# Exponentials of two of eight heads straight from the score accumulators in a fused attention and MLP kernel

### What is the reference?

```python
B, H, S, D = 4, 8, 768, 64
chunk, left_ctx, right_ctx = (32, 16, 8)
scale = 1.0 / np.sqrt(D)
for c in range(S // chunk):
    # k_full, v_full: 8 memory rows and the rows of the chunk with 16 to its left and 8 to its right
    scores = scale * np.matmul(q_c, k_full.transpose(0, 1, 3, 2))
    scores = scores - np.max(scores, axis=-1, keepdims=True)
    a = np.exp(scores)
    a = a / (np.sum(a, axis=-1, keepdims=True) + 1e-09)
    out[:, :, c_start:c_end] = np.matmul(a, v_full)
x = out.transpose(0, 2, 1, 3).reshape(B * S, H * D)
# then: h = x @ w_in; g = P(h) / Q(h); g @ w_out; and the second MLP
```

### What was edited?

VectorE centres six heads instead of eight. ScalarE takes the exponential of heads 6 and 7 from the PSUM banks, one instruction of 96 columns for each, with the negative maximum as its bias operand, and of the other six in place as before. The factor of 1/8, until now the exponential's scale, is applied when the turned q is copied. The negative maximum has two buffers, and TensorE waits for the exponential instead of the centring before it writes the banks again.

```diff
-    neg_max = small("neg_max", [P, H])
+    neg_max = small("neg_max", [P, 2, H])
...
-                nc.scalar.activation(qT[:, f, a, :], bank[7][:, 0:HALF], ACT.Copy).then_inc(turned_copied, 1)
+                nc.scalar.activation(qT[:, f, a, :], bank[7][:, 0:HALF], ACT.Copy, scale=float(D) ** -0.5).then_inc(turned_copied, 1)
...
         def exp(b, pos):
-            act.wait_ge(centred, TPB * b + pos + 1)
-            p = probs[:, pos % 2, :, 0:KEYS]
-            nc.scalar.activation(p, p, ACT.Exp, scale=float(D) ** -0.5).then_inc(exped, 1)
+            t = TPB * b + pos
+            act.wait_ge(centred, t + 1)
+            if t >= 2:
+                act.wait_ge(p_transposed, 2 * (t - 1))
+            for e in range(2):
+                nc.scalar.activation(probs[:, pos % 2, H - 2 + e, 0:KEYS],
+                                     bank[2 * (pos % 2) + e][:, (PAIRS - 1) * KEYS:PAIRS * KEYS], ACT.Exp,
+                                     bias=neg_max[:, pos % 2, PAIRS * (e + 1) - 1:PAIRS * (e + 1)])
+            p = probs[:, pos % 2, 0:H - 2, 0:KEYS]
+            nc.scalar.activation(p, p, ACT.Exp).then_inc(exped, 1)
...
-            nc.vector.tensor_tensor(out=probs[:, pos % 2, :, 0:KEYS].rearrange("p (a e) c -> p e a c", e=2),
-                                    in0=score_bank(pos % 2),
-                                    in1=neg_max[:, :].rearrange("p (e a) -> p e a", e=2).unsqueeze(3)
-                                    .broadcast_to([P, 2, PAIRS, KEYS]), op=ALU.add).then_inc(centred, 1)
+            some = PAIRS - 1
+            nc.vector.tensor_tensor(out=probs[:, pos % 2, 0:2 * some, 0:KEYS].rearrange("p (a e) c -> p e a c", e=2),
+                                    in0=score_bank(pos % 2)[:, :, 0:some, :],
+                                    in1=neg_max[:, pos % 2, :].rearrange("p (e a) -> p e a", e=2)[:, :, 0:some]
+                                    .unsqueeze(3).broadcast_to([P, 2, some, KEYS]), op=ALU.add).then_inc(centred, 1)
...
             if not last or pos < 3:
-                pe.wait_ge(centred, TPB * b + pos + 2)
+                pe.wait_ge(exped, TPB * b + pos + 2)
                 scores(*after(b, pos, 3))
...
             if last and pos >= 3:
-                pe.wait_ge(centred, TILES - (1 if pos == 3 else 0))
+                pe.wait_ge(exped, TILES - (1 if pos == 3 else 0))
...
-        pe.wait_ge(centred, 1)
+        pe.wait_ge(exped, 1)
         scores(0, 2)
```

More of the change, by code:

```diff
@@ L675, in maximum @@
             dve.wait_ge(scored, t + 1)
-            nc.vector.tensor_reduce(out=neg_max[:, :].rearrange("p (e a) -> p e a", e=2), in_=score_bank(pos % 2),
+            nc.vector.tensor_reduce(out=neg_max[:, pos % 2, :].rearrange("p (e a) -> p e a", e=2), in_=score_bank(pos % 2),
                                     axis=AX.X, op=ALU.max, negate=True).then_inc(maxed, 1)
```

### What did one profiled run look like?

The page is one execution under the profiler, slowest core; times in us unless marked ns, Lnnn a source line. Parts: engine busy times, 40 slices in busy tenths (PEclk is TensorE's granted clock), DMA queues, the critical chain, the costliest instruction groups (busy, mean ns, idle before and its releaser), DMA issues.

```text
span 1055.5 us, 16773 instructions
## 1 busy us (share of the span) xinstructions
PE 1040.7 (99%) x6164; PEld 859.9 (81%) x6164; DVE 791.8 (75%) x1145; ACT 598.3 (57%) x985; POOL 197.0 (19%) x196
## 2 busy tenths in 40 slices
PE   7999989999999999999999999999999999999998
PEld 6878877888888888888888888888888888888887
DVE  4159888989989988998998998986663655736660
ACT  4358887877877977877787788832123111411111
POOL 4603332211222222221321212200012001200000
PEclk9999999999999999999999999999999999999999
DMA  9969986211211411221141140154552346323412
GB/s 298 258 159 220 242 222 226 61 40 40 85 45 45 144 60 55 84 95 62 52 134 45 45 174 1 70 203 175 208 208 84 140 149 245 154 100 140 148 62 80
DMA packets 132270, 133.52 MB, mean 126 GB/s; under 512 B 91516, under 2 KB 111996, under 8 KB 126844
## 3 DMA queue, kind: packets, MB, share of 16 engines
q1 hardware_dynamic: 130492, 129.72, 38.0%
q10 hardware_dynamic: 1728, 3.15, 0.8%
HBM read 98.24 MB, written 34.60 MB: 126 GB/s over the span
## 4 chain that ended last, share of the span: by engine, by line
PE 95%; ACT 2%; DMA 2%; issue 1%; DVE 0%; SPq 0%; ACTq 0%; DVEq 0%
PE banks L1626 25%; PE banks L263 24%; PE banks L1686 21%; PE banks L1722 6%; PE banks L1704 6%; PE banks L772 4%; PE banks L791 2%; PE banks L841 2%; PE banks L828 2%; PE banks L819 1%; DMA ring<-second_mlp_products_dram 1%; PE banks L761 1%; ACT pT L564 1%; DMA w_raw<-in_moe_w 1%; PE banks L805 0%
## 5 line engine op out<-in xcount | busy, mean ns | idle before, releaser
L1626 PE MATMUL banks<-g_hi,weights 128*128 128x512 f32 x768 | 251.2, 389 | 1.3 <-ACT xt_sb L580 1.3
L263 PE MATMUL banks<-x_hi,weights 128*128 128x512 f32 x768 | 251.7, 390 | 0.0
L1686 PE MATMUL banks<-weights,ring 128*128 128x512 f32 x1008 | 232.4, 389 | 0.3 <-DMA ring<-second_mlp_products_dram 0.3
L1686 PEld LDWEIGHTS banks<-weights,ring 128*128 128x128 f32 x1008 | 189.2, 188 | 40.0 <-DMA ring<-second_mlp_products_dram 0.8
L1626 PEld LDWEIGHTS banks<-g_hi,weights 128*128 128x128 f32 x768 | 144.1, 188 | 31.3 <-issue 1.4
L263 PEld LDWEIGHTS banks<-x_hi,weights 128*128 128x128 f32 x768 | 144.2, 188 | 30.1
L263 PE MATMUL banks<-x_lo,weights 128*128 128x512 f32 x384 | 149.4, 389 | 0.0
L1626 PE MATMUL banks<-g_lo,weights 128*128 128x512 f32 x384 | 149.4, 389 | 0.0
L1551 DVE TENSOR_TENSOR a<-a,banks 128x512 f32<-128x512 f32 x84 | 57.7, 687 | 64.3 <-PE banks L1686 63.4
L1473 DVE SCALAR_TENSOR_TENSOR sq<-sq,bcoef,habs 128x512 f32<-128x512 f32 x96 | 78.2, 814 | 33.9 <-ACT sq L1283 33.3
L1551 DVE TENSOR_TENSOR b<-b,banks 128x512 f32<-128x512 f32 x84 | 57.5, 684 | 61.4 <-PE banks L1686 61.4
(11 more groups left out here) (124 smaller groups left out, 1575.1 us busy)
## 6 DMA issues: line engine op xcount, KB each, us to landing
ring<-second_mlp_products_dram SPq DMA_DIRECT2D x24, 1792.0 KB, 7.3
v_sb<-in_v SPq DMA_DIRECT2D x44, 160.0 KB
qk_sb<-in_q SPq DMA_DIRECT2D x24, 256.0 KB, 4.1
x_transposed_dram<-y_sb SPq DMA_DIRECT2D x6, 1024.0 KB, 6.5
x_raw<-x_transposed_dram SPq DMA_DIRECT2D x5, 1024.0 KB, 6.4
w_raw<-in_moe_w SPq DMA_DIRECT2D x8, 512.0 KB, 4.6
raw_w<-in_moe_w_in SPq DMA_DIRECT2D x16, 256.0 KB, 3.5
raw_w<-in_moe_w_out SPq DMA_DIRECT2D x16, 256.0 KB, 3.2
```

The lines of the kernel that those rows point to most:

```text
L263: last = nc.tensor.matmul(to[:, :], slot[:, m, a, cols], x[:, c, :], start=c == 0 and n == 0, stop=c == KC - 1 and n == 2)
L1626: last = nc.tensor.matmul(bank[4 + c][:, :], slot[:, m, a, cols], g[:, m % G_BUFS, :], start=m == 0 and n == 0, stop=m == SLOTS - 1 and n ...
L1686: last = nc.tensor.matmul(to[:, :], w[:, c, a, RING_OF[n], :], x[:, c, :], start=c == 0 and i == 0, stop=c == 1 and i == 2)
```

### How long did it take before?

| | before |
|---|---|
| median of 3 runs | 1056.6 us (1056.22 to 1056.94) |
| profiled execution: time, span | 1057.31 us, 1055.5 us |
| busy: PE, DVE, ACT, POOL | 99%, 75%, 57%, 19% of the span |
| 110 to 190 us: PE, DVE, ACT busy | 75.96, 70.37, 64.92 of 80 us |
| granted TensorE clock, in the stretches looked at | 1.00 |
| VectorE's centring (L685), 24 times | 953 ns each |
| VectorE's tile maximum (L676): first and last start | 56.0 us and 162.5 us |

### What happened to the run time?

Slower: a run takes 0.57% more time than it did.

The changed kernel takes 1062.76 us (median of 6 runs, 1062.36 to 1063.48), the kernel before 1057.12 us (6 runs, 1056.22 to 1057.80). The ratio is 1.0057, with a 95% interval of 1.0046 to 1.0067, that is 4.9 to 7.1 us. The profiled execution has a span of 1060.9 us against 1055.5 us, 5.4 us more, with a granted clock of 1.00 in both.

A forecast was written before the change was run, and what follows sets the result against it. TensorE and ScalarE were taken to bind each other through bank 7 in 18 tiles with turns; 0.37 us more a tile gave 6.7 us, counted as 5. Forecast 1061.5 us, 8 times in 10 between 1057.5 and 1065.

The forecast's parts named there:

- ScalarE's pause is no slack: Tiles with turns: ScalarE's 0.72 us pause is another turn's round trip, so a longer exponential lengthens the tile.
- The term: ScalarE's exponentials in the 18 tiles with turns: 0.37 us more a tile, 6.7 us in all, counted as 5.
- some play: Some tiles with turns have a little slack, so 5 us is counted instead of 6.7 us.
- VectorE is off the path: VectorE mostly waits for the exponential; centring a quarter fewer columns saves at most 0.24 us a tile, off the path.
- the prediction's way to the other side: VectorE's four passes really pace TensorE: 0.2 us less on each of 24 tiles, about 1052 us; faster given 0.08.
- The new wait is met in time: Scores on TensorE: their new wait for the exponential should be met before TensorE comes to it.
- TensorE passes it on: All work after the tiles with turns runs on TensorE without slack and passes the loss on.

### Why was the prediction right?

**The cause.** The loss comes from the two instructions that ScalarE gained in every tile. In the tiles with turns, ScalarE's row of copies and TensorE's turns of q and k take turns with bank 7, and the exponential stood in that row. From the exponential's start to the next copy's it took 0.73 us before the change and 1.02 us after, and a tile with turns went from 4.38 to 4.64 us on average. With only the exponential split in three the kernel took 1063.36 us against 1056.74 us, a loss like that of the whole change (1062.76 us against 1057.12 us); with the changed kernel's exponentials moved into the pause in which ScalarE waits for the second turn it took 1055.79 us.

**"ScalarE's pause is no slack."** The prediction said that the 0.7 us in which ScalarE stood idle in a tile was the round trip of a turn, so that a longer exponential would lengthen the tile in spite of it. That held: ScalarE waited 12.7 us in all for turns from 80 to 190 us before the change and 12.8 us after it, while the weight loads of the turns waited 7.9 us for ScalarE's copies instead of 2.9 us. The pause comes before the exponential in ScalarE's order, and it opens only after ScalarE has made its copy of the first turn, so nothing that stands behind it can use it. Where the exponentials were put ahead of it, they filled it.

**The size.** The term was 0.37 us more on ScalarE in a tile, 6.7 us over 18 tiles, cut to 5 us for some play. Measured were 0.29 us in the tile looked at and 0.26 us a tile on average from tile 4 to tile 18; the kernel lost 5.6 us by the medians, 4.9 to 7.1 us by the interval of the ratio. The term that was too large is the cost of the short exponentials and their neighbours: 0.36 us each was worked out, 340 ns were measured, and neighbours overlapped by 0.11 to 0.12 us (two of 340 ns in 0.57 us) instead of 0.10. The 576 columns were right: 0.69 us worked out, 693 ns measured. Some play there was: behind a tile with only two turns the loss was 0.1 us. But the cut for play mostly covered the error in the estimate.

That 5 us came so near is in part luck. The 18 tiles with turns lost 4.5 us, and 0.9 us of the 5.4 us between the two spans were lost outside them, for which the sum had no term. Of these 0.2 us were there already at the first transposes of probabilities, and 0.34 us came in the first tile without turns, where TensorE's product with v waited 1.24 us instead of 0.90 us for ScalarE's copy of the transposed probabilities: ScalarE's longer row again, but not through bank 7. What the last 0.4 us are was not followed.

The Trainium skill, on the page "ScalarE: Activation LUTs", section "What ACT_TABLE_LOAD costs", gives an ACTIVATE with immediate scale and bias as 186 ns and 0.833 ns a column, 93 ns more for each pointer operand, with an overlap of 93 ns between neighbours. By these figures the change would add, as an estimate, 0.37 us a tile (two of 359 ns and one of 666 ns, less one of 826 ns and two overlaps). The trace agrees in the shape of the rule; it lies below the page's figure with 340 ns for a short exponential out of PSUM, above it with 693 ns for the 576 columns, and below it in the sum with 0.29 us.

**"VectorE is off the path."** The prediction said that VectorE's four passes a tile mostly wait for the exponential, and that a shorter centring would gain nothing. The second half is right. With the centring cut to six heads alone the kernel took 1056.35 us, a ratio of 0.9989 to 1.0008 to the kernel before. The 0.2 us a tile turned into a longer wait for the exponential. The first half was loose: from 80 to 190 us VectorE waited 4.5 us for the exponential before the change, and 4.7 us for TensorE's transposes. That VectorE sets the pace was also the prediction's way to the other side, with 1052 us; it had no part in the result.

**"The new wait is met in time."** The scores' new wait for the exponential should be over before TensorE comes to it. Right. With TensorE waiting for the exponential instead of the centring, and nothing else changed, the kernel took 1057.02 us against 1056.74 us, a ratio of 0.9992 to 1.0012.

**"TensorE passes it on."** What the tiles lose, all later work on TensorE should lose too. Right for what was traced: the transposes of probabilities were 0.8 us late in tile 4, 4.4 us in tile 18, and the span ended 5.4 us later.

### What carries over to other kernels?

An engine's idle time is slack only for work that stands before the idle time ends. When two engines hand one buffer back and forth, the pause of each is the other's turn, and an instruction placed behind the pause goes into the period: here 0.26 of 0.29 us a tile, on an engine that is busy for 57% of the span. Before moving work from an engine that waits to one that is waited for, read which of the two ends the other's waits; and see whether the receiver's order has the pause at a place where the new work could be done.

### What did the runs show of the hardware that was not expected?

A short exponential with a bias operand took 340 ns where it read 96 columns from PSUM (changed kernel) and 365 ns where it read them from SBUF (three exponentials alone); for the one of 576 columns, SBUF to SBUF in both, it was the other way round, 693 ns and 673 ns. The scale was 1 in the first kernel and 1/8 in the second, and VectorE's work beside it differed, so the cause of either difference stays open.
